# Middle results kept in SBUF, sums moved between stages, and loads put ahead of stores in a two-layer fp32 feed-forward kernel

## The diff under test

- The mix writes its blocks and GpSimd their sums straight into the buffers (x2.raw) from which the expand's operands are split; y_dram, its 42 stores and 21 loads are gone. The first two of these splits stand in the second mix step, the others of the first set in the third.
- Of the four sums of squared blocks in each expand step two stay (P5, P7); the other two (P6, P3) are made in the output stage by GpSimd, out of loaded operands (g2_sums). The output stage loads five operands of a group instead of seven, into a ring of 10 buffers, and TensorE takes P1 of the next group ahead of P4 and P3 of this one.
- The sums of blocks of the last weight (8 loads and 8 stores of 512 KB) move from the mix into attention.
- In the queue, the stores of a step's own blocks come at the start of the next step, then the next weights' loads, then the stores of its sums. Operands of the last stage are loaded earlier, its weights partly earlier (P1, P2, P6 and P5 before the end of the expand, P7, P4 and P3 after it).
- The last pair's attention result is written into the gate's operand buffers and not stored and loaded.

```diff
...
+WO_SUMS = (P6, P5, P4, P7)
+G2_SPLITS = [(0, P1), (0, P2), (0, P6), (0, P5), (0, P7), (1, P1), (0, P4), (0, P3)]
+G2_SPLITS += [(1, i) for i in (P5, P7, P4, P2, P6, P3)]
+G2_SPLITS += [(k, i) for k in range(2, OUT_GROUPS) for i in (P1, P5, P7, P4, P2, P6, P3)]
+RING_W, RING_G1, RING_G2 = 10, 4, 10
...
+    return {GATE: COMBOS, MIX: 0, EXPAND: 5}[stage_of(t)]
...
-        first = [82, 85, 88, 91, *range(164, 194, 3)]
         self.x2 = Operand(at, sem, "x2", [2, TB],
-                          [(first[i], first[7 + i]) for i in range(COMBOS)]
-                          + [(21 + 3 * i, 3 * i) for i in range(COMBOS)]
-                          + [(131 + 3 * i, 110 + 3 * i) for i in range(COMBOS)])
-        self.x2.loaded = [sem(f"x2_loaded{s}") for s in range(SUPERS)]
+                          [((103, 106, 0, 3, 6, 9, 12)[i], 164 + 3 * i) for i in range(COMBOS)]
+                          + [(110 + 3 * i, 185 + 3 * i) for i in range(COMBOS)]
+                          + [(131 + 3 * i, 82 + 3 * i) for i in range(COMBOS)])
...
+def make_last_xt(dve, ff, s):
+    x = ff.x1
+    dve.wait_ge(ff.rb_loaded, 32 * PAIRS)
+    dve.wait_ge(ff.wp_done, KF1)
+    b21, b22 = (x.raw[x.slot(SUPERS - 1, i)][:, 1, :] for i in (P2, P3))
+    split = SEQ - TB
+    for out, c, first, last in ((b21[:, TB - split:TB], 0, 0, split), (b22[:, 0:HALF - split], 0, split, HALF),
+                                (b22[:, HALF - split:TB], 1, 0, HALF)):
+        dve.tensor_tensor(out, ff.num[s][:, c, first:last], ff.rb[:, c, first:last], ALU.mult)\
+           .then_inc(ff.last_xt_made, 1)
...
+            load_wos(sp, ff, 0, wo_dram)
...
+            store_wos(sp, ff, 0, wo_sum_dram)
...
-            with sp.Fori(2, 5) as i:
-                two_pairs(i)
+            two_pairs(2)
+            load_wos(sp, ff, 1, wo_dram)
+            two_pairs(3)
+            store_wos(sp, ff, 1, wo_sum_dram)
+            two_pairs(4)
+            sp.wait_ge(ff.wos_stored, 128)
...
-            store_x(sp, ff, PAIRS - 1, x_dram)
...
+            for r in range(2):
+                wos_sums(pool, ff, r)
+            x_sums(pool, ff, 0)
...
-                return (gate_c11[t % 2][g][:, :], gate_c12[t % 2][g][:, :], mix_c21[t % 2][g][:, :],
-                        gate_c22[g][:, :])
+                return tuple(x2.raw[x2.slot(t - MIX_FIRST, i)][:, g, :] for i in (P1, P7, P2, P3))
...
+            def store_blocks(t):
+                n, s = divmod(t if stage_of(t) == GATE else t - EXPAND_FIRST, SUPERS)
                 e = stored[t % 2]
                 if stage_of(t) == GATE:
+                    c11, d11, d12 = tiles(2 * t)[0], tiles(2 * t + 1)[0], tiles(2 * t + 1)[1]
                     sp.wait_ge(c21_gated, 2 * t + 2)
                     sp.dma_start(g1_dram[s, P1, :, n, :], c11).then_inc(e, 16)
                     sp.dma_start(g1_dram[s, P2, :, n, :], d11).then_inc(e, 16)
                     sp.wait_ge(out_done, out_count(2 * t + 1))
                     sp.dma_start(g1_dram[s, P3, :, n, :], d12).then_inc(e, 16)
+                else:
                     a, b = ex_first[t % 2], ex_second[t % 2]
                     sp.wait_ge(out_done, out_count(2 * t + 1))
                     for i, tile in ((P1, a[0]), (P2, a[1]), (P4, b[1])):
+                        sp.dma_start(g2_dram[s, i, :, 2 * n:2 * n + 2, :], tile[:, :, :]).then_inc(e, 16)
+            def store_sums(t):
+                n, s = divmod(t if stage_of(t) == GATE else t - EXPAND_FIRST, SUPERS)
+                if stage_of(t) == GATE:
+                    sums = [(i, g1_dram[s, i, :, n, :], tile) for i, tile in (
+                        (P5, gate_sum[1][:, :]), (P6, gate_sum[0][:, :]), (P4, gate_sum[2][:, :]),
+                        (P7, tiles(2 * t)[1]))]
+                else:
+                    rows = slice(2 * n, 2 * n + 2)
+                    sums = [(P5, g2_dram[s, P5, :, rows, :], ex_sum[:, :, :]),
+                            (P7, g2_dram[s, P7, :, rows, :], ex_second[t % 2][0][:, :, :])]
+                for k, (i, to, tile) in enumerate(sums):
+                    sp.wait_ge(sums_made, sums_before(t) + k + 1)
+                    sp.dma_start(to, tile).then_inc(stored[t % 2], 16)
...
-            def load_y(s):
-                for i in range(COMBOS):
-                    sp.dma_start(x2.raw[x2.slot(s, i)][:, :, :], y_dram[s, i]).then_inc(x2.loaded[s], 16)
...
+            def next_units(t, n, s, w, w_dram):
+                if s == 0 and n + 1 < UNIT_PAIRS:
+                    if t > 0:
+                        freed(t - 1, P3)
+                    load_w_top(sp, w, n + 1, w_dram[n + 1])
+                if s == 2 and n + 1 < UNIT_PAIRS:
+                    freed(t, P1)
+                    load_a21(sp, w, n + 1, w_dram[n + 1])
+                    freed(t, P6)
+                    load_a22(sp, w, n + 1, w_dram[n + 1])
...
             for t in range(GATE_STEPS):
                 n, s = divmod(t, SUPERS)
                 if t == 0:
                     sp.wait_ge(ff.wp_done, KF1)
                     load_x(sp, ff, x_dram, 2)
+                else:
+                    store_blocks(t - 1)
+                next_units(t, n, s, w1, w1_dram)
                 if t == GATE_STEPS - 1:
                     landed(t - 2)
                     for p in range(3):
                         load_g1(p)
+                if t > 0:
+                    store_sums(t - 1)
+            store_blocks(MIX_FIRST - 1)
+            freed(MIX_FIRST - 1, P3)
+            load_g1(3)
+            store_sums(MIX_FIRST - 1)
+            load_w_top(sp, w2, 0, w2_dram[0])
+            load_a21(sp, w2, 0, w2_dram[0])
+            load_a22(sp, w2, 0, w2_dram[0])
             for t in range(MIX_FIRST, EXPAND_FIRST):
                 for i in range(COMBOS):
+                    p = COMBOS * (t - MIX_FIRST) + i + RING_G1
                     if p < COMBOS * SUPERS:
                         freed(t, i)
+                        if p % COMBOS == 0:
+                            landed(MIX_FIRST - SUPERS + p // COMBOS)
                         load_g1(p)
             for t in range(EXPAND_FIRST, STEPS):
                 n, s = divmod(t - EXPAND_FIRST, SUPERS)
+                if t > EXPAND_FIRST:
+                    store_blocks(t - 1)
+                next_units(t, n, s, w2, w2_dram)
+                if t == EXPAND_FIRST + 1:
+                    load_wo(P1)
                 if t == STEPS - 2:
                     freed(t - 1, P3)
+                    load_wo(P2)
                 if t == STEPS - 1:
+                    freed(t - 1, P3)
+                    load_wo(P6)
                     load_wo(P5)
+                if t > EXPAND_FIRST:
+                    store_sums(t - 1)
+                if t == STEPS - 2:
+                    landed(t - 1)
+                    for i in (P1, P2, P5, P7, P4):
+                        load_g2(0, i)
+            store_blocks(STEPS - 1)
             freed(STEPS - 1, P3)
+            for i in (P7, P4, P3):
+                load_wo(i)
+            load_g2(1, P1)
+            load_g2(1, P2)
+            store_sums(STEPS - 1)
             for k in range(OUT_GROUPS):
                 q = OUT_FIRST + k
+                more = k + 1 < OUT_GROUPS
+                if more and k > 0:
+                    if (k + 1) % TOKEN_TILES == 0:
+                        landed(STEPS - SUPERS + (k + 1) // TOKEN_TILES)
+                    sp.wait_ge(prod_done, out_products_before(q - 1, P7))
+                    load_g2(k + 1, P1)
+                    sp.wait_ge(prod_done, out_products_before(q - 1, P4))
+                    load_g2(k + 1, P2)
+                if k > 0:
+                    store_out(sp, q - 1)
+                if more:
+                    for i, before in ((P5, P1), (P7, P2), (P4, P6)):
+                        sp.wait_ge(prod_done, out_products_before(q, before))
+                        load_g2(k + 1, i)
...
+                t2, t1, t4 = (x2.raw[x2.slot(n, i)][:, g, :] for i in (P6, P5, P4))
                 made = sums_before(t) + 4 * g
-                pool.wait_ge(stored[(t - 1) % 2], stored_through(t - 1))
-                group_out(pool, q)
+                pool.wait_ge(c12_done, q + 1)
...
             def expand_sums(t):
-                q = 2 * t
                 a, b = ex_first[t % 2], ex_second[t % 2]
-                a11, a12, a21, a22 = a[0][:, :, :], a[1][:, :, :], b[0][:, :, :], b[1][:, :, :]
-                s2, s1, s4 = (x[:, :, :] for x in ex_sum)
-                made = sums_before(t)
-                pool.wait_ge(stored[(t - 1) % 2], stored_through(t - 1))
-                group_out(pool, q + 1)
-                pool.tensor_tensor(s1, a21, a22, ALU.add).then_inc(sums_made, 1)
-                pool.wait_ge(sums_made, made + 1)
-                pool.tensor_tensor(s2, s1, a11, ALU.subtract).then_inc(sums_made, 1)
-                pool.wait_ge(sums_made, made + 2)
-                pool.tensor_tensor(s4, a12, s2, ALU.subtract).then_inc(sums_made, 1)
```

(175 more changed lines are left out.)

324 lines of the change are left out of this document (105 added, 219 removed).

## What the kernel has to compute

```python
def phi(x):                                   # q, k, v: (4, 8, 576, 64) fp32
    proj = np.einsum('bhsd,df->bhsf', x, w_phi)
    proj = proj - np.max(np.abs(proj), axis=-1, keepdims=True)
    return np.concatenate([np.exp(proj), np.exp(-proj)], axis=-1)
q_p, k_p = phi(q), phi(k)
kv, z = np.einsum('bhsf,bhsd->bhfd', k_p, v), np.sum(k_p, axis=2)
num = np.einsum('bhsf,bhfd->bhsd', q_p, kv)
den = np.einsum('bhsf,bhf->bhs', q_p, z)[..., None] + 1e-06
x = (num / den).transpose(0, 2, 1, 3).reshape(2304, 512)
y = ((x @ moe_w1) * (x @ moe_w2)) @ moe_w3 @ moe_w_out         # inner width 1024
out = np.square(np.maximum(y @ moe2_w_in, 0)) @ moe2_w_out     # inner width 2048
```

## The kernel as it stood

| what | value |
|---|---|
| time, median of 3 (lowest to highest) | 1007.1 us (1007.05 to 1009.12) |
| profiled execution: time / span | 1010.51 us / 1008.7 us |
| busy: TensorE, VectorE, ScalarE, GpSimd | 893.4, 579.5, 383.5, 301.6 us |
| DRAM read, written | 109.39 MB, 71.58 MB |
| mean granted TensorE clock | 0.945 |

### One profiled run, no edit

The page is one execution under the profiler, slowest core; times in us unless marked ns, Lnnn a source line. Parts: engine busy times, 40 slices in busy tenths (PEclk is TensorE's granted clock), DMA queues, the critical chain, the costliest instruction groups (busy, mean ns, idle before and its releaser), DMA issues. The chain is left out here.

```text
span 1008.7 us, 16742 instructions
## 1 busy us (share of the span) xinstructions
PE 893.4 (89%) x6644; PEld 840.0 (83%) x6644; DVE 579.5 (57%) x659; ACT 383.5 (38%) x589; POOL 301.6 (30%) x183
## 2 busy tenths in 40 slices
PE   9999999999999999958587977979777449999998
PEld 8888887888899999957587967979777449999998
DVE  4665446663973657843625688666657544444442
ACT  4554445544422233432524432232314244344341
POOL 0200003002744356566440545463644210000000
PEclk9999999999999999979798999989898679999999
DMA  6454445423533332578678834444454686766763
GB/s 222 136 145 147 139 133 168 146 88 111 188 118 115 131 108 94 194 276 285 241 254 314 308 139 163 166 162 164 182 203 189 223 261 190 205 193 197 220 193 98
DMA packets 155293, 181.83 MB, mean 180 GB/s; under 512 B 33888, under 2 KB 122080, under 8 KB 154336
## 3 DMA queue, kind: packets, MB, share of 16 engines
q1 hardware_dynamic: 155232, 181.01, 53.8%
HBM read 109.39 MB, written 71.58 MB: 179 GB/s over the span
## 5 line engine op out<-in xcount | busy, mean ns | idle before, releaser
L1306 PE MATMUL banks<-x_hi,w_hi 128*128 128x384 f32 x672 | 179.0, 348 | 42.4 <-DVE w_lo L154 20.0
L154 DVE TENSOR_TENSOR g_lo<-g_raw,g_hi 128x1024 fp32r<-128x1024 f32 (+1 forms) x84 | 125.4, 1503 | 130.5 <-ACT g_hi L148 130.3
L1306 PE MATMUL banks<-x_lo,w_hi 128*128 128x384 f32 x672 | 175.5, 342 | 0.0
L1306 PE MATMUL banks<-x_hi,w_lo 128*128 128x384 f32 x672 | 174.7, 341 | 0.0
L1306 PEld LDWEIGHTS banks<-x_hi,w_hi 128*128 128x128 f32 x672 | 123.6, 194 | 50.6 <-DVE w_lo L154 22.5
L148 ACT CAST g_hi<-g_raw 128x1024 fp32r<-128x1024 f32 (+1 forms) x84 | 95.8, 1157 | 113.7 <-DMA g_raw<-g_dram 113.5
L1306 PEld LDWEIGHTS banks<-x_lo,w_hi 128*128 128x128 f32 x672 | 125.9, 194 | 0.0
L1306 PEld LDWEIGHTS banks<-x_hi,w_lo 128*128 128x128 f32 x672 | 125.2, 193 | 0.0
L1319 PE MATMUL banks<-wo_hi,g_hi 128*128 128x256 f32 x504 | 73.2, 289 | 31.1 <-ACT out_second L1413 14.0
L1319 PEld LDWEIGHTS banks<-wo_hi,g_hi 128*128 128x128 f32 x504 | 66.4, 196 | 33.3 <-issue 32.5
L1306 PE MATMUL banks<-g_hi,wp_hi 128*128 128x384 f32 x168 | 43.1, 384 | 35.5 <-DVE g_lo L154 21.9
(11 more groups left out here) (117 smaller groups left out, 1423.0 us busy)
## 6 DMA issues: line engine op xcount, KB each, us to landing
g_raw<-g_dram SPq DMA_DIRECT2D x63, 512.0 KB, 4.3
g_raw<-g_dram SPq DMA_DIRECT2D x21, 768.0 KB, 7.2
g_dram<-ex_sum SPq DMA_DIRECT2D x36, 384.0 KB, 2.5
g_dram<-gate_c SPq DMA_DIRECT2D x48, 192.0 KB, 1.9
g_dram<-ex_first SPq DMA_DIRECT2D x24, 384.0 KB, 3.0
g_dram<-ex_second SPq DMA_DIRECT2D x24, 384.0 KB, 3.1
w_raw<-in_w SPq DMA_DIRECT2D x32, 256.0 KB, 3.2
x_raw<-y_dram SPq DMA_DIRECT2D x21, 384.0 KB, 6.0
```

The lines of the kernel that those rows point to most:

```text
L154: dve.tensor_tensor(x.lo[x.slot(n, i)][:, :, :], raw, x.hi[x.slot(n, i)][:, :, :].bitcast(F32), ALU.subtract)\
L1306: done = pe.matmul(bank, w, x, start=(i in (P1, P2, P5) and m == 0 and k == 0), stop=(m == 2 and k == inner - 1), skip_group_check=True)
```

## On the chip

The edit saved 7.4% of the run time.

The kernel after takes 933.1 us, median of 4 runs (930.16 to 940.52), against 1008.1: a ratio of 0.926, 95% interval 0.919 to 0.932. That lies inside the predicted range (893 to 950), 17 us above the predicted 916. The profiled execution took 930.16 us, its span is 928.4 us. DRAM reads fell to 91.40 MB and writes to 53.59 MB, the mean granted clock rose from 0.945 to 0.982.

What follows compares the result with a forecast made beforehand. It took TensorE to set the pace and starve where the change acts. From 1007 us it took 34 (mix), 38 (expand) and 21 (output) and added 2 (attention): 916 us, 8 times in 10 within 893 to 950.

Steps and rivals of the forecast that it cites:

- 137 us lost after the gate: Mix and expand lose 106 us and output 31 against the pace of undisturbed gate steps and output groups.
- Its split of them: Of the 137 us lost, some 80 are idle waits of TensorE, the rest matmuls at a lower granted clock.
- the clock came back: Mix, expand and output: granted clock of 0.65 to 0.92, expected to come back as the gaps go.
- Mix, 34 us predicted: Mix: no DRAM round trip of results, no last weight's sums; 16 of about 50 us lost remain, 34 gained.
- Expand, 38 predicted: Expand: halved GpSimd sums and loads ahead of waiting stores; 18 of 56 us lost remain, 38 gained.
- The waits for the next weights' lo halves: TensorE's waits for w_lo, 20.0 us, fed by halved GpSimd sums and loads put ahead of stores.
- the prediction's list of what would be left in the stage: Expand: its first splits of x named as left over, within 18 of 56 us left there.
- Output, 21 predicted: Output: first operands fetched a step earlier, against waits of 11.07 and 13.97 us; 10 of 31 remain, 21 gained.
- three weights still loaded after the last expand step: Output: three last weights loaded after the expand, named as left over, within 10 of 31 us left there.
- Attention, 2 predicted: Attention: charged 2 us for the last weight's sums and transfers moved there.
- its scenario of a slower kernel (1015 us): 8 MB hold up attention's load queue, output's splits stall every group, clock stays low: 1015 us; slower 0.03.

## Afterwards

### Why the prediction was right, and where its terms were off

The change made the kernel 75 us faster (1008.1 to 933.1 us) because it took work away that starved TensorE in the mix and the expand. The two largest parts were each shown by themselves on the kernel before: with the new order of the queue and only two of GpSimd's four sums per expand step it took 973.3 us, 35 less; with the last weight's loads, sums and stores left out of the mix 988.1 us, 21 less. The rest of the mix's gain (14 us of its 40) and that of the output (20 us, of which 5 came with the order and the two sums) are read from the traces, not isolated.

- Lost time, not matmul time, was to be won. The prediction priced 137 us lost after the gate, measured against the pace of steps at the full clock, and 90 of them came back. Its split of them was off: it took some 80 us as idle waits, where TensorE was idle 105 us in the trace before (139.0 us of mix with 103.5 busy, 230.4 of expand with 192.4, 219.0 of output with 188.0). With the gaps the clock came back, as it said: the granted clock of the mix rose from 0.84 to 0.97, of the expand from 0.92 to 0.97.
- Mix, 34 us predicted, 40 measured: the mechanism was right, late operands behind the last weight's transfers and the round trip. With the last weight's loads, sums and stores left out the mix fell from 139 to 112 us. Which side of them cost the prediction left open. With the transfers kept and only the sums and the waits for them dropped the mix still took 129 us, so the 8 MB of transfers, with the queue's waits for their landing, cost 16.5 us, and the sums 7 to 10.
- Expand, 38 predicted, 30 measured. The waits for the next weights' lo halves went as predicted (18.7 to 2.9 us within the stage); the new order alone brought 6.6 us, the halved sums on top of it 28. The term is off because the prediction's list of what would be left in the stage lacked a wait that the kernel before had already: ScalarE takes a late-loaded split of the last weight in program order ahead of the eviction that TensorE needs. TensorE stood there once before, for 7.10 us; after, it stands 3.71 and 2.65 us in the last two steps, and the granted clock is 0.77 from 696 to 726 us. The kernel before with only the order and the halved sums, where this wait stands once (5.1 us, granted clock 0.89 in the last 30 us), ran the expand in 195.5 us, 5 less than the kernel after; 4 of these 5 us are longer matmuls (181.6 us of busy time against 185.7), not waits.
- Output, 21 predicted, 20 measured: the size was right, the remainder only in part the one it named, so that the sizes agree is in part luck. It expected to lose what is left to three weights still loaded after the last expand step. The longest wait, 8.66 us, ends with a sum that the change moved into this stage: VectorE's split waited 8.4 us for GpSimd, and GpSimd 14.5 us for the load of the next group's operand. The weights have a share in that, since this load was issued at 742.9 us behind theirs (729.9 to 732.4 us); how large it is was not separated.
- Attention, 2 predicted, 10 to 13 measured: the step of the prediction that failed. It charged 2 us for 8 MB of transfers and their sums in the queue of attention, without a working, and named the danger only in its scenario of a slower kernel (1015 us). With the moved work left out the kernel took 919.9 us instead of 933.1 and the mix began at 414 us instead of 427; with only the transfers kept and the sums dropped it began at 431 (one run). So it is not the sums, and not the unrolled loop, which stayed. The denominators of each pair go through DRAM and back in the same queue, and VectorE waits for them in program order: 22 us of waits became 47, and of TensorE's waits for the projections that VectorE makes next, 1.3 us became 8.8. The delay grows where the four groups of moved transfers stand, to 12.6 us at 140 us, and is still 11.6 us at 252 us. It isn't made up: TensorE, busy 121 of the 125 us behind the last group, has almost no idle time there to take it from.

The stages account for 11 of the 17 us by which the forecast of 916 us was missed: attention cost 8 us more, the expand gave 8 and the output 1 less, and the mix gave 6 more, which by luck hid part of the rest. The other 6 lie between the profiled executions and the medians. With 13 us for attention in place of 2 the sum would have given 1007 - 93 + 13 = 927 us.

### What to carry to other kernels

Price moved work at its new place by what waits behind it there: 8 MB, with the waits for their landing, cost 16.5 us in the stage they left and about as much (13 us) in the stage they went to. Look for the small transfer that a pipeline turns on. Bulk put into its queue delays the turns at which it stands, and where the engine that sets the pace is busy nearly all the time the delay stays to the end. A predicted size that comes true does not show that what is left is what was named: look at what ends the last long wait. And when an engine off the path feeds the path through a second one, here GpSimd's sums and VectorE's splits and squares, work taken off it comes back on the path: here two sums of about 2 us a step, 49 us of GpSimd's time over twelve steps, gave 28 us of the stage.

### What the runs showed of the hardware

- In the expand with the new order of the queue, VectorE's subtractions of two SBUF operands took 1147 ns (128x512) and 1569 ns (128x768) while GpSimd made four sums a step, 921 and 1186 ns with two; its additions of an SBUF and a PSUM operand took 550 ns in both. The squares of ex_first, whose two operands are one SBUF tile, fell from 1098 to 861 ns, those of ex_second stayed at 604. In the kernel before one such square took 1.62 us beside a sum of GpSimd (at 621.32 us) and 0.56 us with GpSimd idle (at 632.83). The Trainium skill, page "SBUF — State Buffer", section "SBUF: two separate sides", says that GpSimd and VectorE take one pair of ports in turns, and that VectorE's operations with two SBUF inputs are among those met by it while GpSimd reads SBUF. The trace agrees: only operations with two SBUF inputs became shorter.
- A store of 2.2 KB took 3.57 and 4.05 us in the kernel after (at 106.09 and 165.08 us), issued right behind a store of 288 KB (median 4.0 us). In the kernel without the moved work it took 1.58 us at 239.31, nearly 6 us behind such a store.
- Moving the 16 transfers to GpSimd's queue left the mix at 129 us, as did keeping them on SyncE's queue without the sums. The Trainium skill, page "DMA: Bandwidth & Descriptors", section "Issuing engines are not separate DMA queues", says that transfers of all issuing engines share the same DMA engines. That agrees with a cost that stays with the transfers, though each of the two runs kept waits of its own and doesn't prove it.
